# Moving the gate logits of a finished block from TensorE to GpSimd, ScalarE and VectorE

**Profile.** One profiled execution on the slowest core, in us unless ns is written; L12 is line 12 of the kernel. 1 busy time (PEld: TensorE's weight loads), 2 busy tenths in 40 slices (PEclk: granted clock), 3 DMA queues, 4 the chain that ended last, 5 costly groups with the idle time before them and its releaser, 6 DMA issues.

```text
span 823.3 us, 16427 instructions
## 1 busy us (share of the span) xinstructions
PE 786.5 (96%) x5334; PEld 748.6 (91%) x5335; DVE 517.6 (63%) x1076; ACT 260.5 (32%) x590; POOL 359.8 (44%) x330
## 2 busy tenths in 40 slices
PE   7869899999999999999999999998999999999994
PEld 7869899999999999999999999998889899999983
DVE  5655665556556556656555555576876777677772
ACT  3134234335335335334433433445000112021330
POOL 4326754433434433533532433246410354348792
PEclk9779899999999999999999999999999999999998
DMA  9875843333422431333423400535421061516640
GB/s 176 168 161 130 194 85 59 58 59 59 86 53 45 91 55 29 80 59 56 87 59 59 87 1 1 171 107 154 127 64 30 19 217 41 176 23 189 191 148 24
DMA packets 154384, 75.68 MB, mean 92 GB/s; under 512 B 108015, under 2 KB 148463, under 8 KB 154320
## 3 DMA queue, kind: packets, MB, share of 16 engines
q1 hardware_dynamic: 142128, 48.86, 29.2%
q10 hardware_dynamic: 9120, 17.30, 7.0%
q0 software_dynamic: 3072, 8.68, 2.8%
HBM read 62.89 MB, written 13.18 MB: 92 GB/s over the span
## 4 chain that ended last, share of the span: by engine, by line
PE 62%; issue 19%; DVE 7%; POOL 6%; POOLq 2%; ACT 1%; DMA 1%; DVEq 0%; SPq 0%; ACTq 0%
PE bank_h L1237 20%; PE bank_o L1404 19%; PE bank_b L1299 5%; POOL expert_w L542 5%; PE bank_c L1291 2%; PE bank_c L1304 2%; PE bank_o L1484 2%; PE bank_a L1310 2%; PE bank_h L1383 1%; PE bank_a L1279 1%; PE bank_h L1459 1%; PE bank_b L1279 1%; PE bank_c L1318 1%; DVE decay L970 1%; PE bank_h L1378 1%
## 5 line engine op out<-in xcount | busy, mean ns | idle before, releaser
L595 POOL TENSOR_TENSOR g_lo<-g,g_hi 128x384 fp32r<-128x384 f32 x111 | 120.5, 1086 | 225.3 <-ACT g_hi L672 225.3
L542 POOL TENSOR_TENSOR expert_w<-raw,expert_w 128x1024 fp32r<-128x1024 f32 (+2 forms) x48 | 105.1, 2216 | 111.5 <-ACT expert_w L643 111.5
L672 ACT CAST g_hi<-g 128x384 fp32r<-128x384 f32 x128 | 66.0, 516 | 232.8 <-DVE g L835 214.6
L1404 PE MATMUL bank_o<-wout_hi,g_hi 128*128 128x320 f32 x384 | 129.9, 338 | 3.2 <-POOL g_lo L595 2.1
L1404 PE MATMUL bank_o<-wout_hi,g_lo 128*128 128x320 f32 x384 | 120.2, 313 | 0.0
L1404 PE MATMUL bank_o<-wout_lo,g_hi 128*128 128x320 f32 x384 | 120.0, 313 | 0.0
L1484 PE MATMUL bank_o<-expert_w,hT_hi 128*128 (+1 forms) x448 | 101.3, 314 | 4.7 <-DVE hT_lo L1169 2.9
L643 ACT CAST expert_w<-raw 128x1024 fp32r<-128x1024 f32 (+2 forms) x48 | 44.0, 980 | 186.5 <-PE bank_h L1463 126.5
L835 DVE TENSOR_TENSOR g<-relu 128x384 f32<-128x384 f32 x128 | 76.6, 599 | 11.3 <-ACT relu L732 10.8
L1404 PEld LDWEIGHTS bank_o<-wout_hi,g_hi 128*128 128x128 f32 x384 | 73.6, 192 | 7.4 <-POOL g_lo L595 2.5
L1484 PEld LDWEIGHTS bank_o<-expert_w,hT_hi 128*128 128x128 f32 x448 | 74.0, 188 | 5.7 <-issue 5.7
(11 more groups left out here) (268 smaller groups left out, 1634.7 us busy)
## 6 DMA issues: line engine op xcount, KB each, us to landing
forget_bc<-forget_rows SPq DMA_DIRECT2D x48, 256.0 KB, 4.6
raw<-in_moe_w_dram ACTq DMA_DIRECT2D x12, 512.0 KB, 3.7
raw<-in_moe_w_dram ACTq DMA_DIRECT2D x12, 480.0 KB, 6.4
ex_x<-regions SPq DMA_DIRECT2D x28, 192.0 KB, 2.3
q_in<-in_q_dram SPq DMA_DIRECT2D x24, 160.0 KB, 3.3
k_in<-in_k_dram SPq DMA_DIRECT2D x24, 160.0 KB, 4.0
v_in<-in_v_dram SPq DMA_DIRECT2D x24, 160.0 KB, 4.3
o_in<-in_o_gate_dram SPq DMA_DIRECT2D x24, 160.0 KB, 4.2
```

What stands on the lines that cost most here:

```text
L542: pool.tensor_tensor(lo, raw[0:rows, slot, 0:cols], hi[0:rows].bitcast(F32), ALU.subtract).then_inc(lo_split, 1)
L595: pool.tensor_tensor(g_lo[:, r, :], g[:, s, :], g_hi[:, r, :].bitcast(F32), ALU.subtract).then_inc(glo_ready, 1)
L672: act.copy(g_hi[:, r, :], g[:, s, :]).then_inc(ghi_ready, 1)
L1404: ins = pe.matmul(bank_o[j][:, 0:DM], part[:, r, t], w[:, f, :], start=(f == 0 and n == 0), stop=(f == NF - 1 and n == 2))
```

**Old kernel.**

| | before |
|---|---|
| median of 3 runs | 819.94 us (818.16 to 826.71) |
| the profiled execution's own time, and its span | 825.45 us, 823.3 us |
| PE, PEld busy | 96%, 91% |
| DVE, ACT, POOL busy | 63%, 32%, 44% |
| chain that ended last | PE 62%, issue 19%, DVE 7%, POOL 6% |
| DMA | 75.68 MB, mean 92 GB/s |

**Computes.**

```python
def _moe_ref(x, w_in, w_out):                # x 3072x320, w_in 320x2048, w_out 2048x320
    h = x @ w_in
    r = np.maximum(h, 0.0)
    g = r * r
    return (g @ w_out).astype(np.float32)

def _moe2_ref(x, w_gate, w1, w2):            # w_gate 320x8, w1 8x320x1024, w2 8x1024x320
    logits = x @ w_gate
    expert_idx = np.argmax(logits, axis=1)
    logits_shift = logits - logits.max(-1, keepdims=True)
    probs = np.exp(logits_shift)
    probs /= probs.sum(-1, keepdims=True) + 1e-09
    gate_w = probs[np.arange(N), expert_idx]
    ...
    out[mask] = gate_w[mask, None] * ye      # ye: relu(x @ w1[e]) @ w2[e]
```

**Patch.** For blocks m = 1 to 6 the gate logits are no longer computed by TensorE. The gate weights are loaded twice more, broadcast to all 128 partitions (1.3 MB written to SBUF), and ScalarE turns them once into one row of 320 for each expert (`gate_cols`). For each of the 12 steps 3 to 14, GpSimd multiplies one tile of x2 by one of the rows of experts 0 to 3, and ScalarE sums the product one step later with `accum_out`; that makes three tiles by four experts. For experts 4 to 7 VectorE multiplies and sums in one instruction, one or two at a time, in the steps 3, 5, 7, 8, 10, 12 and 13. The transposes, the small products and ScalarE's copies go. The new tiles lie in parts of `raw` and of x2T, so two token tiles of the recurrence are loaded ahead of the gate weights, and the loads of the first expert's weights wait for the last sums.

```diff
--- before.py
+++ after.py
@@ -62,13 +62,16 @@
     AWAY = 1 << 22
     STEPS = 5
     RING = 2
-    TURN_AT = 3
-    LOGITS_AT = TURN_AT + 9
-    CHOOSE_AT = LOGITS_AT + 3
+    TERMS_AT = 3
+    VTERMS_AT = {3: 2, 5: 2, 7: 1, 8: 2, 10: 2, 12: 1, 13: 2}
+    POOL_E = 4
+    PTERMS, VTERMS = TB * POOL_E, TB * (E - POOL_E)
+    CHOOSE_AT = TERMS_AT + 12
     LAG = 2
     RANKS_AT, SCATTER_AT, STORED_AT, SPLIT_AT = 1, 4, 9, 5
     PADDED = 2
     STORED = 16 * TB
+    assert sum(VTERMS_AT.values()) == VTERMS and min(VTERMS_AT) == TERMS_AT
     assert DM == 2 * P + KR and KR == HP and NC == 2 * TB and NF == STEPS * TB + 1 and BLOCKS == 2 * B
 
 
@@ -120,6 +123,7 @@
 
     PC = F2
     PIECES = 6
+    KA = 176
     raw_at = top[0]
     (raw,) = region(("raw", (P, PIECES, PC), F32))
     RING_AT = 2
@@ -127,6 +131,10 @@
     forget_bc, end = at(
         raw_at, ("forget_bc", (P, 2, HB * P), F32), ("forget_bc2", (P, 2, HB * P), F32))
     assert end <= raw_at + 4 * RING_AT * PC
+    (gate_cols, gate_top), end = at(raw_at + 4 * RING_AT * PC, ("gate_cols", (P, E, DM), F32), ("gate_top", (P, KA, E), F32))
+    assert end <= top[0]
+    (terms, summed), end = at(end - 4 * KA * E, ("terms", (P, 2, DM), F32), ("summed", (P, 2, DM), F32))
+    assert end <= top[0]
 
     acts_at = top[0]
     xT_hi, xT_lo, xT_rest, relu, g, g_hi, g_lo = region(
@@ -153,6 +161,8 @@
     x2T_at = top[0]
     (x2T,) = region(("x2T", (P, TB, 3, P), F32))
     x2T_end = top[0]
+    (gate_low,), end = at(x2T_at, ("gate_low", (P, DM - KA, E), F32))
+    assert end <= x2T_end
     ident, ones, after, in_fac, from_start, aend_bc, wg, first, hot, logit_sums, shifted, top_logit, best, esum = region(
         ("ident", (P, P), F32), ("ones", (P, P), F32R), ("after", (P, P), F32R), ("in_fac", (P, NC, B * H), F32),
         ("from_start", (P, NC, B * H), F32), ("aend_bc", (P, B * H, NC), F32), ("wg", (P, 3, E), F32),
...
@@ -433,7 +443,13 @@
             for e in range(E):
                 for n in range(PADDED):
                     sp.dma_start(regions[e * REGION + n * P:e * REGION + (n + 1) * P, :], pad[:, :]).then_inc(regions_padded, 16)
-            for n in range(NC, 2 * NC - 1):
+            load_tile(1, 0)
+            load_tile(1, 1)
+            sp.wait_ge(lo_split, NFP)
+            gates = w_gate.rearrange("k e -> (k e)")
+            sp.dma_start(gate_top[:, :, :].rearrange("p k e -> p (k e)"), gates[0:KA * E].partition_broadcast(P)).then_inc(gate_cols_in, 16)
+            sp.dma_start(gate_low[:, :, :].rearrange("p k e -> p (k e)"), gates[KA * E:DM * E].partition_broadcast(P)).then_inc(gate_cols_in, 16)
+            for n in range(NC + 2, 2 * NC - 1):
                 load_tile(n // NC, n % NC)
             for b in range(B - 2):
                 for n in range(NC - 1, NC + 2):
@@ -444,6 +460,8 @@
 
             sp.wait_ge(decays, 2 * TILES)
             sp.wait_ge(ordered, 1)
+            sp.wait_ge(pterm_summed, PTERMS * (BLOCKS - 2))
+            sp.wait_ge(vterm_summed, VTERMS * (BLOCKS - 2))
             expert = expert_labelled(sp, 0)
             for n in range(NEP):
                 load_expert_piece(sp, 0, n, expert)
@@ -577,6 +595,8 @@
                             scatter(1 - block_par(tiles))
                         if step == STORED_AT and later:
                             pool.sem_inc(rows_free, 1)
+                        if later and tiles is not None and TERMS_AT <= step < TERMS_AT + PTERMS:
+                            make_term(m, step - TERMS_AT, block_par(tiles))
                         if tiles is None and step == 10:
                             pool.wait_ge(dest_ready, BLOCKS)
                             scatter(0)
@@ -586,6 +606,15 @@
                         n = (step - SPLIT_AT) // 2
                         split_lo(n, *expert_piece(0, n), NFP + n + 1)
 
+            def make_term(m, k, par):
+
+                if m == 1 and k == 0:
+                    pool.wait_ge(gate_turned, 2)
+                n = (m - 1) * PTERMS + k
+                pool.wait_ge(x2_copied, (m - 1) * TB + k // POOL_E + 1)
+                need(pool, pterm_summed, n - 1)
+                pool.tensor_tensor(terms[:, n % 2, :], x2[:, par, k // POOL_E, 0:DM], gate_cols[:, k % POOL_E, :], ALU.mult).then_inc(pterm_ready, 1)
+
             def glo(m, f):
 
                 if m * NF + f < 0:
@@ -692,16 +721,19 @@
                 act.wait_ge(shift_ready, m + 1)
                 act.activation(shifted[:, :, :], shifted[:, :, :], ACT.Exp).then_inc(exp_ready, 1)
 
-            def take_turned(m, step):
-
-                k = step - TURN_AT
-                act.wait_ge(h_ready, m * NF + step + 1)
-                if step < LOGITS_AT:
-                    act.copy(x2T[:, k // 3, k % 3, :], bank_h[step % 2][:, BT:BT + P]).then_inc(turn_copied, 1)
-                else:
-                    j = step - LOGITS_AT
-                    act.wait_ge(hot_ready, m)
-                    act.copy(logit_sums[:, j, :], bank_h[step % 2][:, BT:BT + E]).then_inc(logits_copied, 1)
+            def turn_gate():
+
+                act.wait_ge(gate_cols_in, 32)
+                act.copy(gate_cols[:, :, 0:KA], gate_top[:, :, :].rearrange("p k e -> p e k")).then_inc(gate_turned, 1)
+                act.copy(gate_cols[:, :, KA:DM], gate_low[:, :, :].rearrange("p k e -> p e k")).then_inc(gate_turned, 1)
+
+            def sum_term(m, k):
+
+                n = (m - 1) * PTERMS + k
+                act.wait_ge(hot_ready, m)
+                act.wait_ge(pterm_ready, n + 1)
+                act.activation(terms[:, n % 2, :], terms[:, n % 2, :], ACT.Copy,
+                               accum_out=logit_sums[:, k // POOL_E, k % POOL_E:k % POOL_E + 1]).then_inc(pterm_summed, 1)
 
             def split_xhi(b, c):
 
@@ -723,8 +755,8 @@
                         split_xhi(tiles[0], tiles[1] + TB - 1)
                     if m is not None:
                         ghi(m, step - 1)
-                        if prev and tiles is not None and TURN_AT <= step < CHOOSE_AT:
-                            take_turned(m, step)
+                        if prev and tiles is not None and TERMS_AT < step <= TERMS_AT + PTERMS:
+                            sum_term(m, step - TERMS_AT - 1)
                         if prev and step == RANKS_AT:
                             take_ranks(m)
                         act.wait_ge(h_ready, m * NF + step + 1)
@@ -747,6 +779,8 @@
                             act.wait_ge(tile_in[par], b * (64 * NC // 2) + 64 * (c // 2 + 1))
                             need(act, x_written, n)
                             act.activation(osig[:, :, :], o_in[:, par, :, :], ACT.Sigmoid).then_inc(sig_ready, 1)
+                    if m == 1 and step == LAG:
+                        turn_gate()
                     if prev and step == (7 if tiles is None else CHOOSE_AT):
                         exp_logits(m - 1)
                     for n in ffn_pieces_at(m, step):
@@ -889,6 +923,19 @@
                 else:
                     dve.wait_ge(rows_free, k)
                 dve.tensor_scalar(dest_i[:, :], dest_f[:, :], float(AWAY), None, ALU.add).then_inc(dest_ready, 1)
+
+            def sum_terms(m, step, par):
+
+                if m == 1 and step == TERMS_AT:
+                    dve.wait_ge(gate_turned, 2)
+                done = sum(n for at_step, n in VTERMS_AT.items() if at_step < step)
+                for k in range(done, done + VTERMS_AT.get(step, 0)):
+                    j, e = k // (E - POOL_E), POOL_E + k % (E - POOL_E)
+                    dve.wait_ge(x2_copied, (m - 1) * TB + j + 1)
+                    n = (m - 1) * VTERMS + k
+                    need(dve, vterm_summed, n - 1)
+                    dve.scalar_tensor_tensor(summed[:, n % 2, :], x2[:, par, j, 0:DM], 1.0, gate_cols[:, e, :], ALU.mult, ALU.mult,
+                                             accum_out=logit_sums[:, j, e:e + 1]).then_inc(vterm_summed, 1)
 
             def take_logits(n, src):
 
@@ -1050,7 +1097,8 @@
                     if prev and step == RANKS_AT + 1:
                         destine(m)
                     if prev and tiles is not None and step == CHOOSE_AT:
-                        dve.wait_ge(logits_copied, (m - 1) * TB + TB)
+                        dve.wait_ge(pterm_summed, m * PTERMS)
+                        dve.wait_ge(vterm_summed, m * VTERMS)
                         top_of(m - 1)
                     if tiles is None and step == 6:
                         take_logits(1, bank_a)
@@ -1059,6 +1107,8 @@
                         glo(m, step - 1)
                     if m is not None:
                         square(m, step)
+                        if prev and tiles is not None:
+                            sum_terms(m, step, block_par(tiles))
                     if prev and tiles is not None and step == CHOOSE_AT:
                         choose(m - 1)
                         gate(m - 1, block_par(tiles))
@@ -1318,7 +1368,7 @@
```

(27 more changed lines are left out.)

**After the run.** Slower: a run takes 1.7% more time than it did.

The changed kernel took 838.29 us (median of 4 runs, 832.28 to 840.27), beside 822.23 us for the kernel before (4 runs). The ratio is 1.0171 (95% interval 1.0121 to 1.0222): slower by 1.7%. (The quotient of the two medians, 1.0195, lies within the interval.) The profiled execution of the changed kernel has a span of 837.0 us.

The account below looks back on a forecast made before the run. TensorE was taken to bound the kernel, busy 64.92 of 65 us. The sum was 819.9 - 17.8 (work removed) + 3 (scatter queue and gate columns) = 805 us, 8 times in 10 between 799 and 815.

Parts of the forecast that it names:

- What leaves TensorE: TensorE's queue, six blocks: 54 transposes at 0.11 us and 18 steps' gate products at 0.66 us go, 17.8 us.
- Both keep over 20 us free: In a 65 us block GpSimd gains 10.5 us and VectorE 6 us of work, each keeping over 20 us free.
- ScalarE loses as many copies as it gains sums: On ScalarE, the copies that go were taken to offset the added sums, with no time charged.
- The queue behind the scatters: Step after the scatters: scatter, product, vw, g_lo queue on GpSimd, ScalarE holds relu back; 0.3 us a block.
- Turning the gate columns: Turning the gate weights into columns was to cost 1 us once.
- The slower way: GpSimd delivers g_lo 0.4 us late in 72 steps, 29 us come back: 831 us; slower by over 1%: 0.08.

**Why the prediction was wrong.**

**The main cause.** The change took 17.8 us of work off TensorE, but put the replacing work right ahead of and beside VectorE's scans, so the attention probabilities (probs) and the recurrence's state came late. TensorE stood idle for 14.4 us in blocks 1 to 6 (0.5 us before), and its granted clock fell from 1.00 to 0.50 behind idle gaps of step 8. With the same instructions in other steps of the same blocks, and nothing else changed, the kernel took 805.9 us, 0.9805 of the kernel before (0.9739 to 0.9872), in place of 838.3 us.

**What leaves TensorE: right.** The prediction took 0.11 us for a transpose and 0.66 us for a step's gate products, 17.8 us in all. Undisturbed steps became shorter by 0.11 us and by 0.57 to 0.70 us, and with the work placed well the six blocks took 368.8 us in place of 387.5 us. That is 18.7 us. Some 3.9 us of it are two falls of the clock that the kernel before had and this one has not, so about 3 us of the 17.8 us still went into small waits.

**"Both keep over 20 us free", so the work is off the path: the step that failed.** The shares of busy time were near, though each piece cost more than forecast (GpSimd's product 1.04 us in place of 0.88, VectorE's multiply-and-sum 0.59 us and an accumulator read of 0.08 us in place of 0.5): in a block of 67 us VectorE was busy for about 48 us and GpSimd for 38 us. But the shares say nothing about the order. The path that counted was not g_lo, which the prediction looked at and for which TensorE waited under 6 us. It was relu, the copies of qT and kT and xT on ScalarE, then xT_lo, the scans and probs on VectorE, then the products with probs on TensorE. Its spare time stands in the timeline of before, here for a step 8 and a step 13, VectorE's lines and then TensorE's:

```profile
277.21 3.12 DVE L970 TENSOR_TENSOR_SCAN decay<-forget_bc,ident 128x512 f32<-128x512 f32 x2
...
281.88 0.69 DVE L977 TENSOR_TENSOR probs<-bank_c,decay 128x512 f32<-128x512 f32 x1 [1.10 <-issue]
282.49 0.68 DVE L977 TENSOR_TENSOR probs<-bank_a,decay 128x512 f32<-128x512 f32 x1
...
284.68 1.88 PE L1299 MATMUL bank_b<-vw,probs 128*128 128x41 f32 x16
```

```profile
302.43 0.69 DVE L977 TENSOR_TENSOR probs<-bank_c,decay 128x512 f32<-128x512 f32 x1 [0.85 <-issue]
303.04 0.68 DVE L977 TENSOR_TENSOR probs<-bank_a,decay 128x512 f32<-128x512 f32 x1
...
305.70 1.96 PE L1299 MATMUL bank_b<-vw,probs 128*128 128x41 f32 x16
```

Probs were done 1.5 us (step 8) and 2.0 us (step 13) ahead of their use, and VectorE was idle for another 1.1 and 0.85 us right before them, where the kernel makes it wait for the products of qT and kT. So the scans could have ended 2.6 and 2.8 us later at no cost. In step 8 the change made the path 3.6 us later: 2.1 us on ScalarE, nearly all of it the wait for a product queued behind three scatters, 0.8 us of VectorE's sums ahead of the scans, and 0.65 us of slower scans. TensorE came 0.2 us sooner, for two transposes that were gone. 3.6 + 0.2 - 2.6 = 1.2 us; the wait measured in that block was 1.28 us. In step 13 TensorE came 1.2 to 1.3 us sooner, because the gate products that left its queue had stood ahead of the wait. The same sum gives the waits of three kernels there:

| added work | probs later by | sum | measured in step 13 |
|---|---|---|---|
| moved off the scans of step 6 and from behind the scatters, left on the scans of step 11 | 2.7 us | 2.7 + 1.2 - 2.8 = 1.1 us | waits 1.08 us; kernel 826.1 us |
| GpSimd's products off all scans and scatters | 1.6 us | 1.6 + 1.2 - 2.8 = 0.0 us | weight loads wait 0.3 us; 815.4 us |
| VectorE's sums off the scans as well | 0.5 us | 0.5 + 1.3 - 2.8 = -1.0 us | probs 1.0 us early; 805.9 us |

Removing work from the engine that bounds a kernel uses up spare time of what feeds it, where that work stood ahead of a wait.

**"ScalarE loses as many copies as it gains sums": right in number, not in time.** The 72 sums took 469 ns each and 188 ns for the accumulator read, and the copies of x2T 263 ns. ScalarE isn't near its limit (about 31 of 67 us), but its sums stand ahead of relu and xT: where it summed two products in a row, the path of step 13 was late by 1.2 us before it reached VectorE, and by 0.75 us where it summed one.

**The queue behind the scatters: named, and priced too low.** The prediction had this place and gave it 0.3 us a block. ScalarE alone waited 2.0 us there. With that one product put elsewhere the kernel took 824.9 us, 13.4 us less. With only VectorE's two sums ahead of the scans of step 6 put elsewhere it took 825.8 us, 12.5 us less, and with both moved 826.1 us. So the two delays don't add up: taking away either shortened the wait of step 8 and took most of its slow clock away, and the time then stopped at that of the kernel before, as step 13 took the wait over.

**Turning the gate columns, priced at 1 us once: about right.** Steps 5 and 6 of block 1 took 0.9 us longer together than those of the other blocks even in the kernel that took 805.9 us. What held them wasn't isolated.

**The slower way, "g_lo late because both engines run slower side by side": half right.** The slowing was there: the product y with den went from 485 to 1080 ns, and a pair of scans from 3.12 to 3.77 us. But it bit through the scans and the state, not through g_lo, and it was one of three delays on the path. With GpSimd's products kept off the scans and the scatters, and VectorE's sums left ahead of the scans of step 11, the kernel took 815.4 us.

**What a wait costs: not in the prediction at all.** In four blocks TensorE's wait of step 8, 1.3 us in the third of the six blocks, was followed by several us at half clock, and in a fifth by a stretch about half as long. From the granted clocks of the stretches, 15.6 us were lost to the slower clock in blocks 1 to 6, beside 3.9 us before (two blocks at 0.97). With six extra products, whose result nobody uses, put into that gap in each block the clock stayed at 1.00 through step 8, and the kernel was 5.3 us faster with more work in it. The Trainium skill, "TensorE: Matmul & The Clock Gate", section "What's actually happening", puts the clock down to how busy the array has been of late, not to a boost; by that rule an idle gap costs more than itself, and in step 8 the trace agrees (0.50 behind the gap, 1.00 with the gap filled).

**The account for blocks 1 to 6.** -17.8 us of work, +13.9 us idle (14.4 - 0.5), +11.7 us of clock (15.6 - 3.9) give +7.8 us; measured were 399.3 - 387.5 = +11.8 us. The remaining 4 us are not labelled by the profile. TensorE's weight loads were idle for 21 us more than before (30.4 us of the 405 us of these blocks, 9.3 us of 390 us), where its products were for 13.9 us more, so the overlap of loads and products around the waits is a likely place. This wasn't isolated.

**What to carry to other kernels.**

Before moving work to an engine that is "40% idle", find the chain that feeds the bounding engine step by step, and read in the timeline how long before its use each product is ready, and how long the engine that made it had been idle before: together 2.6 to 2.8 us here, in steps of 3 to 6 us. Place the added work where no item of that chain follows right behind it on its engine, and not behind a queue of scatters; here placement alone was worth 32 us. When work leaves the bounding engine ahead of a wait, the spare time of that wait shrinks, so look for the next wait after each repair.

**What the runs showed of the hardware.**

VectorE instructions with two inputs in SBUF and GpSimd's products slow each other. The product y took 466 ns at the least and 1285 ns as its median in the changed kernel. GpSimd's 128x320 product took 745 ns at the least, 892 ns as its median, and up to 1794 ns beside a scan. The Trainium skill, "SBUF — State Buffer", section "SBUF: two separate sides", says that the two engines share a pair of ports which one instruction holds whole while the other is blocked. The trace fits a block rather than a mild sharing: a 0.48 us product started beside a g_lo of 1.01 us took 1.33 us, and it ended 0.3 us after g_lo. Probs, which read one of their two inputs from PSUM, kept their 680 ns beside a g_lo (started at 289.35 and 289.41 us in the changed kernel).

A gap of about 1.3 us on TensorE, with light products behind it, was followed here by 5 us and more at 0.50 of the clock. A gap alone doesn't settle it: with GpSimd's work off the scans TensorE still waited for the state for up to 0.7 us and for x_tile for up to 1.1 us, ahead of transposes, and the clock was 1.00 in all of blocks 1 to 6. Nor is a gap needed: in the kernel before, the clock fell between 308 and 309 us of the span with TensorE busy throughout, behind light products with 8, 41 and 82 columns. The filled gap of step 8 shows that there the idle time was one of the conditions. The others were not isolated.
